# Scaling each attention head's turned output on ScalarE instead of VectorE

## What was changed

The output's scaling moves from VectorE (one multiplication over all five tiles) to ScalarE (one activation with a per-row scale for each tile). It stands behind the exponential issued in the fourth slot, and for the last head behind the copies of its output. In one head VectorE's `slot_number(0)` goes from the fourth slot to the fifth, behind a wait for `x_done`.

```diff
+            def scale_output(g):
+                act.wait_ge(lgh_done, g + 1)
+                act.wait_ge(misc_ready, g + 1)
+                for t in range(QT):
+                    last = nc.scalar.activation(x[:, t, g * DH:(g + 1) * DH], psum[:, BTURN, t * FD:t * FD + DH],
+                                                ACT.Copy, scale=den[:, t:t + 1])
+                last.then_inc(x_done, 1)
...
                     if not (last and t == QT - 1):
                         exps(*ahead(g, v, t, 1))
+                    if t == TURN and not first:
+                        scale_output(g - 1)
...
             evac_ot(G - 1, 0)
             evac_ot(G - 1, 1)
+            scale_output(G - 1)
...
-            def scale_output(g):
-                nc.vector.tensor_tensor(x[:, :, g * DH:(g + 1) * DH], turned(0, DH),
-                                        den[:, :].unsqueeze(2).broadcast_to([P, QT, DH]),
-                                        ALU.mult).then_inc(x_done, 1)
...
                     if t == TURN and not first:
                         scale_logits(g - 1)
-                        scale_output(g - 1)
...
-                    if g == PLACE0 and t == TURN:
+                    if g == PLACE0 and t == QT - 1:
+                        dve.wait_ge(x_done, g)
                         slot_number(0)
-                    if g == PLACE0 and t == QT - 1:
                         scatter_index(0)
...
             gate_input(1)
-            scale_output(G - 1)
             gate_weight(1)
```

## The program it belongs to

```python
q_pool = q.reshape(B, H, S // 2, 2, D).mean(axis=3)          # 576 rows of queries per head
scores = scale * np.matmul(q_pool, k.transpose(0, 1, 3, 2))   # 576 x 1152
attn = np.exp(scores - np.max(scores, axis=-1, keepdims=True))
attn = attn / (np.sum(attn, axis=-1, keepdims=True) + 1e-09)
x = np.matmul(attn, v)                                        # head_dim 64
...
logits = x @ w_gate                                           # first mixture: 8 experts
expert_idx = np.argmax(logits, axis=1)
...
```

## Where the time went without the edit

| what | value |
|---|---|
| median of 3 runs | 1342.04 us (1341.78 to 1343.69) |
| the profiled execution | 1340.81 us, span 1339.1 us |
| TensorE busy | 1296.7 us (97%) |
| VectorE busy | 508.0 us (38%) |
| ScalarE busy | 505.7 us (38%) |
| window 130 to 165 us: TensorE, VectorE, ScalarE busy | 35.00, 33.35, 28.15 us |
| the same window: granted TensorE clock | 1.00 |

### Profiler output for the unedited kernel

One profiled execution on the slowest core, in us unless ns is written; L12 is line 12 of the kernel. 1 busy time (PEld: TensorE's weight loads), 2 busy tenths in 40 slices (PEclk: granted clock), 3 DMA queues, 4 the chain that ended last, 5 costly groups with the idle time before them and its releaser, 6 DMA issues.

```text
span 1339.1 us, 20887 instructions
## 1 busy us (share of the span) xinstructions
PE 1296.7 (97%) x7688; PEld 1213.4 (91%) x7688; DVE 508.0 (38%) x1313; ACT 505.7 (38%) x1031; POOL 502.9 (38%) x423
## 2 busy tenths in 40 slices
PE   7989999968999999999999999999999999999998
PEld 6989999967999999898999999999999999999997
DVE  8979999962222222145222222222222222222221
ACT  6757777764665454113113113113113113113110
POOL 6265557519888677004204104104105005005100
PEclk9989999988999999999999999999999999999999
DMA  4932223127566644001101101101101102100000
GB/s 135 281 109 90 89 90 121 63 92 249 154 175 202 193 147 158 32 0 63 64 1 64 63 0 63 63 0 63 63 0 69 57 0 78 47 0 0 23 24 18
DMA packets 63072, 107.23 MB, mean 80 GB/s; under 512 B 6598, under 2 KB 21190, under 8 KB 63008
## 3 DMA queue, kind: packets, MB, share of 16 engines
q1 hardware_dynamic: 58416, 96.99, 21.7%
q10 hardware_dynamic: 2816, 5.01, 1.8%
q0 software_dynamic: 1776, 4.37, 0.9%
HBM read 94.92 MB, written 11.81 MB: 80 GB/s over the span
## 4 chain that ended last, share of the span: by engine, by line
PE 91%; DVE 3%; issue 1%; ACT 1%; DMA 1%; POOL 1%; POOLq 0%; DVEq 0%; ACTq 0%
PE psum L1279 36%; PE psum L1292 29%; PE psum L1311 8%; PE psum L1149 6%; PE psum L1139 5%; PE psum L1164 5%; PE psum L1182 1%; DMA raw<-in_moe_w_dram 1%; POOL wsplit L479 1%; DVE raw L772 1%; PE psum L1268 1%; DVE acts L781 1%; DVE small L772 0%; ACT acts L564 0%; ACT raw L571 0%
## 5 line engine op out<-in xcount | busy, mean ns | idle before, releaser
L1279 PE MATMUL psum<-acts,wsplit 128*128 128x384 f32 (+1 forms) x3072 | 515.4, 328 | 0.0
L1279 PEld LDWEIGHTS psum<-acts,wsplit 128*128 128x128 f32 x3072 | 509.3, 189 | 1.8
L1292 PE MATMUL psum<-wsplit,acts 128*128 128x512 f32 x1728 | 397.3, 390 | 0.0
L1292 PEld LDWEIGHTS psum<-wsplit,acts 128*128 128x128 f32 x1728 | 323.7, 188 | 66.0
L479 POOL TENSOR_TENSOR wsplit<-raw,wsplit 128x512 fp32r<-128x512 f32 x128 | 162.7, 1295 | 492.1 <-ACT wsplit L564 492.1
L686 ACT ACTIVATE acts<-psum 128x384 fp32r<-128x384 f32 (+1 forms) x256 | 120.5, 471 | 560.9 <-PE psum L1279 560.8
L997 DVE SCALAR_TENSOR_TENSOR acts<-psum,acts 128x384 fp32r<-128x384 f32 (+1 forms) x256 | 136.1, 533 | 359.2 <-ACT acts L686 359.0
L484 POOL TENSOR_TENSOR wsplit<-raw,wsplit 128x512 fp32r<-128x512 f32 x128 | 161.3, 1301 | 110.8 <-ACT wsplit L564 110.8
L564 ACT ACTIVATE wsplit<-raw 128x512 fp32r<-128x512 f32 (+1 forms) x259 | 155.3, 623 | 85.2 <-PE psum L1292 75.0
L564 ACT ACTIVATE acts<-psum 128x384 fp32r<-128x384 f32 (+2 forms) x304 | 123.1, 448 | 121.4 <-PE psum L1311 55.5
L1106 DVE SCALAR_TENSOR_TENSOR x<-psum,pr,x 128x512 f32<-128x512 f32 x63 | 47.3, 751 | 293.1 <-PE psum L1292 293.1
(11 more groups left out here) (136 smaller groups left out, 605.6 us busy)
## 6 DMA issues: line engine op xcount, KB each, us to landing
raw<-in_moe_w_dram SPq DMA_DIRECT2D x64, 1024.0 KB, 5.2
raw<-in_k_dram SPq DMA_DIRECT2D x15, 576.0 KB, 5.8
small<-in_q_dram SPq DMA_DIRECT2D x15, 576.0 KB, 3.8
raw<-in_v_dram SPq DMA_DIRECT2D x16, 288.0 KB, 4.1
slots_in<-zero SPq DMA_DIRECT2D x1, 4608.0 KB, 19.3
x<-slots_in ACTq DMA_DIRECT2D x7, 576.0 KB, 4.9
out_dram<-zero SPq DMA_DIRECT2D x1, 2304.0 KB, 28.0
x<-slots_in ACTq DMA_DIRECT2D x1, 432.0 KB, 4.0
```

The costliest lines, as they stand in the source:

```text
L1279: last = mm(psum[:, f % HBANKS, 0:w], w1s[a][:, c, f * P:(f + 1) * P], src[z][:, c, cols], start=(c == 0 and (a, z) == (0, 0)), stop=(c == ...
L1292: last = mm(psum[:, bank, :], hs[a][:, f, t0:t0 + P], w2s[z][:, f, :], start=(i == 0), stop=(i == 3 * FC - 1))
```

## On the chip

Run time went up by 0.8%.

| | before | after |
|---|---|---|
| median | 1341.91 us (4 runs, 1340.52 to 1343.69) | 1352.91 us (4 runs, 1349.94 to 1355.14) |
| ratio | | 1.008, 95% interval 1.0057 to 1.0103 |
| the profiled execution | 1340.81 us, span 1339.1 us | 1352.81 us, span 1351.1 us |
| TensorE, VectorE, ScalarE busy | 1296.7, 508.0, 505.7 us | 1297.1, 499.7, 516.1 us |
| window 130 to 165 us: the same three | 35.00, 33.35, 28.15 us | 33.17, 30.47, 27.29 us |

The account below looks back on a forecast made before the run. TensorE was taken to bound attention heads 1 to 15: an exponential 0.8 us late, less about 0.1 us slack, stalls each 0.7 us. That adds 10.5 us to the kernel before, giving 1352 us, between 1344 and 1360.

Parts of the forecast that it names:

- TensorE sets the pace, and VectorE's saving is worth little: Heads 1 to 15, attention stage: TensorE busy all 35.0 us from 130 to 165 us; VectorE's 0.48 us saving worth little.
- The copies wait for the logits and then for five activations: Heads 1 to 15: fifth-slot copies wait for logits' scaling (133.64 us), then five activations (0.7 us), beginning near 134.35.
- A slack of 0.1 us, so 0.7 us of stall: Before TensorE's transposes of the next head's first tile: exponential 0.8 us late, about 0.1 us slack, 0.7 us stall left.
- 15 heads at 0.7 us make 10.5 us: Attention stage, heads 1 to 15: each keeps 0.7 us of TensorE stall, 10.5 us in all.
- Nothing from the last head: Last head: its output's scaling comes before a longer chain and moves nothing.
- The other side, ScalarE's idle time takes the work and VectorE's saving counts, 1336 us: Heads 1 to 15: VectorE paces, ScalarE absorbs activations; about 0.4 us off each, 1336 us; faster by over 0.2%: 0.07.

## Afterwards

### Why the prediction was right

The forecast was 1352 us, and 1352.9 was measured. The direction and the mechanism held. That the sum came out so close is partly luck: the stall of a head was put a quarter too low, and the number of heads that lengthen the kernel too high. The main cause of the 11.0 us is that the five activations stand on the path that feeds TensorE: the program lets them start only when VectorE has scaled the logits, and the copies and the exponential that TensorE needs next queue behind them. In the trace after, TensorE sits idle for about 0.9 us in nearly every head before the transposes of the next head's first tile, and a head takes 17.38 us instead of 16.45. With one activation instead of five at the same place (the other four tiles of the output left zero) the kernel took 1342.7 us and a head 16.57. With five such activations that wait for nothing, added to the kernel before, it took 1342.2, against 1341.9 to 1342.0 for the kernel before.

Point by point:

- *TensorE sets the pace, and VectorE's saving is worth little.* Right for the kernel before. With the output's scaling on VectorE cut to a fifth (the rest left zero) and nothing added to ScalarE, the kernel took 1341.8 us, ratio 1.0001 (0.9989 to 1.0014). In the changed kernel VectorE spends what it is spared, and more, waiting 1.42 us a head for the late copies. Its order of work now counts in another way: the logits' scaling stands behind the fourth slot's subtractions and moves, and ScalarE waits for it.
- *The copies wait for the logits and then for five activations.* Right; the order of events was the forecast one. The activations were mis-sized: I estimated 0.14 us each from wider copies, and they take 0.20, so 1.00 us and not 0.7. The copies then took 0.63 us and not 0.69. From VectorE's scaling of the logits to the start of the exponential it is 135.96 - 134.10 = 1.86 us after, and 134.25 - 133.44 = 0.81 before: 1.05 us late, where I had 0.8. An estimate from the Trainium skill's page "VectorE: DVE Perf Modes", section "The TRN2 errata — SBUF-src ops pay a fixed extra latency per instruction", would have come closer: its table gives ScalarE from PSUM 172 cycles plus one per column at 1.2 GHz, so 236/1.2 = 197 ns for 64 columns. The trace agrees, with 1.00 us for five.
- *A slack of 0.1 us, so 0.7 us of stall.* The slack was right, and 1.05 - 0.1 = 0.95 is close to the 0.93 us by which the period grew.
- *15 heads at 0.7 us make 10.5 us.* The product came out near the measured 11.0 because two errors cancelled. The stall was 0.93 us and not 0.7, but not all heads pass it on. The twelve periods from the fourth to the last grew by 11.2 us in the profiled executions, and the first three, taken together, did not grow:

| periods between scalings of the logits | before | after |
|---|---|---|
| 1 to 3 | 58.21 us | 56.87 us |
| 4 to 7 | 65.79 us | 69.53 us |
| 8 to 15 | 124.50 us | 131.96 us |

In the first three, GpSimd waits 19.8 us before and 19.9 us after for one load of queries, and TensorE has one long idle time, 4.42 us before and 3.44 after. It goes on at 75.2 to 76.0 us in all six kernels timed, with and without a longer head. So the waits of the heads up to there shorten this one and do not lengthen the kernel. The first three periods also differ between kernels whose heads take the same time (56.8 to 58.2 us), so their sum is known only to about a microsecond.

Up to the last scaling of the logits the profiled execution after is 300.83 - 290.83 = 10.0 us longer. The whole is 12.0 us longer, but the last 2 us are not shown to be the change's: from that scaling to the end, where TensorE's work is the same, the six traces take 1048.3 to 1051.9 us.

- *Nothing from the last head.* Its scaling did not delay the end by itself: from the last scaling of the logits to the first transposes of the expert stage it is 14.05 us before (304.88 - 290.83) and 14.09 after (314.92 - 300.83).
- *Missed: the step that numbers the slots.* The forecast did not price VectorE's move of it from the fourth slot to the fifth in one head. The period that holds it went from 17.51 to 19.50 us, 1.0 us more than the change costs elsewhere. Two of its operations on 5 columns now last as long as the operations of GpSimd beside them (the rows stand in the last section), and behind them TensorE waits three times, 1.5 us in all, for VectorE's subtractions, where it waited 0.55 us before. The move alone does not cost this: in the changed kernel with one activation in place of five the step is moved too, and that period and the next are 17.50 and 16.56 us, close to 17.51 and 16.52 before the change. What differs is when the step meets GpSimd's work. With the output's scaling one slot later the period is 17.52, but the next is 17.51, 0.85 us above that kernel's usual head; there another operation of VectorE on 5 columns, on the row sums, lasts 1.02 us beside GpSimd.
- *The other side, ScalarE's idle time takes the work and VectorE's saving counts, 1336 us.* Both halves fail separately. The idle time does take five activations that wait for nothing, but the moved ones were not allowed to start in it; and the saving counts for nothing.

### What to carry to other kernels

An engine's idle time is worth only what can start in it: look at when the semaphores come on which the moved work waits, and at what waits behind it in that engine's order, before looking at the engine's busy share. Here 1.04 us of idle time stood in the right slot and was all gone when the semaphore came. The input itself was there earlier: in the kernel before, TensorE ended the turn at 131.37 + 1.23 = 132.60 us and ScalarE was idle until 133.37. So the next thing to try is a wait for the inputs themselves, the turned output and `den`, in place of the one for the logits; it is untested. The same five activations one slot later cost 2.8 us instead of 11. A saving on an engine that does not hold up the pace-setter is worth nothing, here at 95% busy. When one wide operation is split into several narrow ones, price them from narrow ones.

### What the runs showed of the hardware

The place from which a narrow activation reads shows in its cost. Five of 64 columns take 1.00 us when they read PSUM (the changed kernel) and 1.19 us (132.72 - 131.53) when they read SBUF (the kernel before with five added that wait for nothing), 0.20 and 0.24 each. The type written differs too, and no run separates it from the place. The same table of the Trainium skill ("VectorE: DVE Perf Modes", the section on the errata) gives 224 cycles plus one per column for SBUF, an estimate of 240 ns; the trace agrees.

VectorE's smallest operations can last as long as GpSimd's large ones beside them. These are the two last steps of the slot numbering in the changed kernel, on 5 columns, and GpSimd beside them:

```profile
209.74 1.35 DVE L905 TENSOR_TENSOR st<-st 128x5 f32<-128x5 f32 x1
211.13 0.96 DVE L906 SCALAR_TENSOR_TENSOR sidx<-st 128x5 uint32<-128x5 f32 x1
```

```profile
209.64 1.43 POOL L471 TENSOR_TENSOR acts<-small,acts 128x576 fp32r<-128x576 f32 x1
211.03 2.04 POOL L507 TENSOR_TENSOR x<-x,st 128x512 f32<-128x512 f32 x2
```

The first ends at 211.09, when GpSimd's subtraction ends at 211.07, and the second near the middle of a pair of multiplications. The same operation on 5 columns, in the last head where GpSimd is idle, took 0.17 us in the kernel before:

```profile
294.01 0.17 DVE L900 TENSOR_TENSOR st<-st 128x5 f32<-128x5 f32 x1
```

The Trainium skill says why this may be, in "SBUF — State Buffer", section "Summary: rules for kernel authors": with two SBUF inputs on VectorE while GpSimd reads SBUF, the one that issues second blocks until the first finishes. The rows fit that. So do the same steps in the two other changed kernels: with one activation the first lasts 0.44 us and ends at 204.96, where a conversion of GpSimd ends at 204.94, and one slot later 0.35 us and ends at 206.14, beside one that ends at 206.13. But no run took the overlap away and nothing else, so it stays an explanation and is not shown.
